# Attention, dense layer and experts on one core: the next step's score product and copy placed ahead of this step's value and gate products

## The diff under test

On TensorE the score product of step st + 1 is issued behind the second part of the dense work of step st and ahead of the value product, the gate products and the row transposes of step st. On ScalarE the copy of these scores comes ahead of the copy of the values, and the copy of the dense layer's output rows now follows both. Step 0 has its score product and copy ahead of the loop. No operation is added or left out.

```diff
@@ ScalarE
             act.wait_ge(s["const_ready"], 3)
+            copy_scores(0)
             for st in range(LOOP):
                 u = st - LAG
                 dense = block_at(st)
-                if st < NS:
-                    copy_scores(st)
                 if 0 <= st - 2 < NS:
                     exps(st - 2, 0)
                     exps(st - 2, 1)
@@
                         copy_h(m, 4 * i + 3)
                     if i in (2, 4):
                         absolute(m, (i - 2) // 2, 1)
+                if st + 1 < NS:
+                    copy_scores(st + 1)
+                if 0 <= u < NS:
+                    copy_x(u)
+                for m, i in dense:
                     if i in (6, 7):
                         copy_y(2 * m + i - 6)
-                if 0 <= u < NS:
-                    copy_x(u)
                 for m, i in dense:
                     if i == 8:
                         copy_logits(2 * m)
@@ TensorE
+            scores(0)
             for st in range(LOOP):
                 u = st - LAG
-                if st < NS:
-                    scores(st)
                 dense(st, 0)
                 if 0 <= u < NS:
                     turn_probs(u)
                 dense(st, 1)
+                if st + 1 < NS:
+                    scores(st + 1)
                 if 0 <= u < NS:
                     weighted_values(u)
                 if st >= LOOP - 2:
```

## The computation

```python
scores = scale * np.matmul(q, k.transpose(0, 1, 3, 2))
kth = np.partition(scores, -top_k, axis=-1)[..., -top_k:-top_k + 1]
attn = softmax of scores where scores >= kth
x = (attn @ v), heads joined                 # 2304 x 512
h = x @ w_in                                 # 2304 x 2048
y = (h * np.cos(h)) @ w_out                  # 2304 x 512
e_idx = np.argmax(y @ w_gate, axis=1)        # one of 8 experts per row
out = gate * sigmoid(y @ w_output_gate)[e_idx] * (np.maximum(y @ w1[e_idx], 0) @ w2[e_idx])
```

## Where the time went without the edit

| what | us |
|---|---|
| median of 3 runs | 1310.39 (1309.89 to 1312.98) |
| the profiled execution | 1311.28 |
| its span in the profile | 1308.9 |
| TensorE busy (PE) | 1211.9 (93%) |
| VectorE busy (DVE) | 843.3 (64%) |
| ScalarE busy (ACT) | 620.6 (47%) |
| GpSimd busy (POOL) | 556.2 (42%) |
| first to last score copy (start) | 8.4 to 793.0 |

### One profiled run, no edit

The page is one execution under the profiler, slowest core; times in us unless marked ns, Lnnn a source line. Parts: engine busy times, 40 slices in busy tenths (PEclk is TensorE's granted clock), DMA queues, the critical chain, the costliest instruction groups (busy, mean ns, idle before and its releaser), DMA issues. The chain is left out here.

```text
span 1308.9 us, 17489 instructions
## 1 busy us (share of the span) xinstructions
PE 1211.9 (93%) x5746; PEld 776.0 (59%) x5747; DVE 843.3 (64%) x1690; ACT 620.6 (47%) x1032; POOL 556.2 (42%) x622
## 2 busy tenths in 40 slices
PE   2658999999999999999999998994999999999996
PEld 1436758758668578587686585772444444444443
DVE  7999998898999999989989997062111111111110
ACT  3455775776776857757757767240011111111110
POOL 2444664664654846646636557036111111111120
PEclk9977999999999999999999999997899999999998
DMA  9000011000011000010100000030441534340000
GB/s 354 13 9 17 10 49 40 26 9 17 19 38 49 19 25 18 9 37 21 57 17 10 17 1 1 17 135 19 157 154 36 182 135 156 136 163 32 23 6 0
DMA packets 31625, 73.02 MB, mean 56 GB/s; under 512 B 5658, under 2 KB 5658, under 8 KB 31040
## 3 DMA queue, kind: packets, MB, share of 16 engines
q1 hardware_dynamic: 25984, 62.43, 13.5%
q0 software_dynamic: 5568, 9.65, 2.3%
HBM read 64.55 MB, written 11.45 MB: 58 GB/s over the span
## 5 line engine op out<-in xcount | busy, mean ns | idle before, releaser
L667 DVE MAX8 tops<-scores_left 128x8 f32<-128x576 f32 x432 | 304.3, 745 | 0.0
L367 POOL TENSOR_TENSOR probs<-scores,probs 128x576 f32<-128x576 f32 x144 | 217.0, 1530 | 65.4 <-ACT probs L478 64.9
L921 PE MATMUL dense_banks<-weights,h_T 128*128 128x512 f32 x512 | 234.8, 602 | 10.4 <-POOL h_T L387 10.4
L910 PE MATMUL dense_banks<-x_T,weights 128*128 128x256 f32 x1024 | 234.9, 382 | 0.0
L669 DVE MATCH_REPLACE8 scores_left<-tops,scores_left 128x576 f32<-128x576 f32 x288 | 211.4, 740 | 0.0
L910 PEld LDWEIGHTS dense_banks<-x_T,weights 128*128 128x128 f32 x1024 | 190.1, 190 | 34.8 <-issue 11.1
L1038 PE MATMUL score_banks<-weights,x_gathered_T 128*128 x400 | 183.0, 601 | 1.0 <-DVE x_gathered_T L815 1.0
L1057 PE MATMUL dense_banks<-weights,expert_h_T 128*128 x400 | 183.8, 592 | 0.0
L921 PEld LDWEIGHTS dense_banks<-weights,h_T 128*128 128x128 f32 x512 | 93.0, 191 | 114.4 <-issue 95.1
L820 DVE COPY expert_h_T<-dense_banks 128x512 f32<-128x512 f32 x25 | 17.3, 692 | 186.3 <-PE dense_banks L1048 186.3
L667 DVE MAX8 tops<-scores 128x8 f32<-128x576 f32 x144 | 101.4, 745 | 46.0 <-ACT scores L492 45.9
(11 more groups left out here) (149 smaller groups left out, 1439.2 us busy)
## 6 DMA issues: line engine op xcount, KB each, us to landing
weights<-in_moe_w SPq DMA_DIRECT2D x16, 2048.0 KB, 10.9
k_T<-in_k_T SPq DMA_DIRECT2D x16, 320.0 KB, 3.2
v_rows<-in_v_blocks SPq DMA_DIRECT2D x16, 320.0 KB, 3.4
y_rows<-y_rows_sb SPq DMA_DIRECT2D x18, 256.0 KB, 2.0
q_T<-in_q_tiles SPq DMA_DIRECT2D x16, 256.0 KB, 3.0
weights<-in_moe_w_in SPq DMA_DIRECT2D x1, 4096.0 KB, 17.2
weights<-in_moe_w_out SPq DMA_DIRECT2D x1, 4096.0 KB, 24.6
q_T_blocks<-in_q_mixed SPq DMA_DIRECT2D x2, 512.0 KB, 3.9
```

Source lines behind the costliest of these rows:

```text
L367: nc.gpsimd.tensor_tensor(ex, SS[:, u % 3, i, :], ex, ALU.subtract).then_inc(s["masked_done"], 1)
L667: V.max(top, src).then_inc(s["tops_done"], 1)
L910: last = MM(HO[:, f % 2, 0:BT], win[:, kd, f * P:(f + 1) * P], XT[:, m % 2, kd, :], start=kd == 0, stop=kd == KD - 1)
L921: last = MM(HO[:, t, :], HS[:, f, t * P:(t + 1) * P], wout[:, f, :], start=f == 0, stop=f == NF - 1)
```

## Measured

The edit hardly moved the run time (+0.34%).

The kernel after took 1315.39 us in the median (1314.17 to 1317.68), the kernel before 1310.51 us (1309.89 to 1313.43), each in 8 runs; the ratio is 1.0034 (95% interval 1.0024 to 1.0045). The change makes the kernel 4.9 us slower, where 6.5 us less had been forecast.

The account below looks back on a forecast made before the run. TensorE was taken to bound the kernel where the change acts. Gains of 7 us in waits and 1.5 us at the loop's end, less 2 us, gave 6.5 us off 1310.4, about 1304 us; range 1296 to 1312, 8 times in 10.

Parts of the forecast that it names:

- TensorE bounds the kernel where the change acts: Between 400 and 500 us TensorE is busy 98.15 of 100 us, VectorE 96.04; from 33 to 100 us VectorE sets the pace.
- no product is added or removed: Whole kernel: the change adds or removes no product and no copy; no size was given for TensorE's own time.
- a score tile comes about 1.4 us sooner: Each step: the score product no longer follows the value product, at least 1.09 us sooner, about 1.4 with copy and gaps.
- TensorE's waits for the chain behind VectorE: 8.0 us for GpSimd's gating, 5.6 for copied transposed probabilities; about 1.2 us off each of 12 waits, half counted, 7 us.
- Another 1.5 us was to be won at the end of the loop: End of the loop: the last score tile's chain ends sooner, 1.5 us gained.
- The first hidden product of a block: It follows the value product without the 1.24 us score product as cushion for the value copy; 0.3 us in 8 blocks, 2 us lost.
- The stated way to the other side: ScalarE: value and output copies queue 1.12 us behind the score copy, TensorE waits in 8 blocks; 1319 us; slower given 0.10.

## Review

### Why the prediction was wrong

The main cause: the new order makes TensorE itself slower. Its products use the array in three shapes, full, half of the rows (scores) and half of the columns (most of the value product). Before, a step went full, columns, rows, full. With the scores ahead of the values it goes full, rows, full, columns, full, since the value product begins with a full one: four changes of shape instead of three. In the profiles every change lengthens the distances between single products around it, by 0.15 us into the half columns and by 0.20 us otherwise, so an ordinary step takes 10.70 us instead of 10.51. From step 12 to 74 that made 6.1 us more work (690.9 to 697.0), on the engine that sets the pace. Twelve steps whose scores or values use the full array, and which have the same number of changes in both orders, took the same time. With the full value product put last the scores stayed early and the kernel took 1311.15 us, at the old time (ratio 1.0006, 0.9995 to 1.0017). With that same edit in the kernel before, where nothing is early, the loss came by itself: 1314.26 us. With the full value product in the middle of the narrow ones, five changes, the kernel took 1323.80 us and an ordinary step 10.85 us.

The Trainium skill, page "TensorEngine Tiling (Array Packing)", section "Key Properties", says "Mode switching requires drain: Changing tiling mode (not just tile) drains the TensorE". The traces agree, for the change between half rows and half columns too: around each change of an ordinary step the products start 0.15 or 0.20 us later than at their even distance.

Point by point:

- That TensorE bounds the kernel where the change acts was right. All that it lost in work showed up, less what its waits took up.
- The prediction noted that no product is added or removed, and went on without a term for TensorE's own time: this is the step that failed. The sum held the same products to cost the same in any order. The missing term is 6.1 us: 4.8 us in 24 ordinary steps, and nearly all the rest in twelve steps with 0.10 us each.
- That a score tile comes about 1.4 us sooner was roughly right in ordinary steps. The copy started 7.07 us behind the transposes before and 5.86 us after, 1.2 us sooner. In the step with the sine passes ScalarE is busy with them, and it was 0.2 us (7.06 to 6.84 us in step 38).
- That TensorE's waits for the chain behind VectorE, put at 13.6 us, shrink by 7 us was wrong twice. Of the 13.6 us, two waits of 2.65 and 1.68 us lay at 100 and 110 us, where VectorE sets the pace and TensorE's waits cost nothing. And the waits for GpSimd's gating do not hang on when scores come. In the kernel before, VectorE takes up the tile there 3.7 us after it is copied, since it is behind with its dense reductions. With three quarters of one reduction pass left out, TensorE's waits fell from 13.2 to 4.5 us and the time to 1299.92 us. In the kernel after they fell by 2.5 us, but by as much (2.4) in the kernel with the full value product last and late scores. A slower TensorE comes later to a gate that opens at a time of its own. With early scores and TensorE's work back at its old size (the full value product last) the waits were 12.6 us against 13.2, so early scores themselves gave 0.6 us at most. And four of the six waits for the copied probabilities were of 0.34 us or less, so 1.2 us could not be taken from each.
- Another 1.5 us was to be won at the end of the loop: the two waits there went from 1.48 and 2.35 to 1.29 and 2.35 us, a gain of 0.2 us.
- The first hidden product of a block was to wait for the copy of the values, 2 us in all: too much. Two waits of 0.36 and 0.28 us in the whole loop.
- The stated way to the other side, value copies that queue behind the score copy on ScalarE, was the wrong one. Where it was made real, with the value product first and its copy last, it cost 15.5 us, but in the change TensorE multiplies the values last as well, and the copies keep the order of the products. With TensorE's order alone changed the kernel took 1320.96 us, so ScalarE's part of the change helps.

The books of the 4.8 us between the profiles at step 74: 6.1 us of work, 2.5 us fewer waits, and 1.2 us that the kernel after was late at step 12. That last term arose in TensorE's first dense group, which took 5.41 us after and 4.18 before, at a mean granted clock of 0.58 and 0.70 from 110 to 120 us. It is not the order's own: with the old order in the first twelve steps the kernel took 1315.83 us and its profile was as late there, and another kernel with the new order ran that group in 3.72 us and was 0.6 us earlier than the kernel before. Why the clock rose sooner in one than in the other stays open.

### What to carry to other kernels

Count the changes between array shapes along the order of a full TensorE before moving a product: one more of them in a step, at 0.2 us in 24 steps and at 0.1 us in twelve that hold small full products beside it, cost more than the earlier start gave. A wait of an engine is worth what its last cause is worth: look whether the waiting data was late or lay ready while the engine worked off something else. Here, moving the copy and the gate products that TensorE truly waited for gave 9.0 us (1300.98 us against 1310.0), and moving the scores to the best place tried 0.75 us (1309.99 against 1310.74), which is hardly clear of the noise (ratio 0.9982 to 1.0000).

### What the runs showed of the hardware

- Every change of TensorE's array shape costs time: 0.15 us into half columns and 0.20 us otherwise, from half columns to half rows too (0.20 us where 0.10 is the even distance, then 0.34 where it is 0.24). The next product's weights are then loaded with it and not ahead of it. Ordinary steps with three, four and five changes took 10.51, 10.70 and 10.85 us. To and from small full products (gates, row transposes) a change costs less: steps with one kind of them lost 0.10 us.
- Busy time hides this price: for the same 572 records TensorE was busy 99.87 us in the slower kernel and 98.78 us in the faster one. The share rises (98.55 against 98.15 of 100 us) while the kernel gets slower.
- After waits of 1.48 and 2.35 us, 1.5 us of products between them, the mean granted clock was 0.66 or 0.56 over the next 5 us, and eight products took 5.40 or 6.75 us instead of 3.70. After a single wait of 3.05 us it stayed at 1.00 in one kernel, after one of 3.04 us it was 0.66 in another, and after one of 2.36 us, in the kernel with less reduction, the same eight products took 5.29 us. The length of the wait alone does not tell what the clock does. A gain ahead of such a place can be lost there: a lead of 2.4 us shrank to 1.0 us.
